# Attention, low-rank mixing and two feed-forward layers on one core: five places around single pauses of TensorE

## What was changed

Five edits, of order and of engine; no work is added or taken out. The biases of heads 4 to 7 are made by ScalarE ahead of the first pair, where VectorE made them after pairs 1 and 2. The products `up(0, 1)` and `up(0, 2)` move from behind the last values to between the last pair's transposes, and ScalarE's copy of the first sum moves with them. VectorE's first low part stands ahead of two additions. `c12(0)` and its relu stand ahead of the low parts of the third unit's weights, and ScalarE's sums of the fourth unit's weights behind a copy of sums. In a column group's first unit the last low part stands ahead of `c22`, and three sums for the way down come some steps earlier.

```diff
@@ -112,8 +112,8 @@
 WC_STORE = {p + 4: ms for p, ms in WC_AFTER.items()}
 
 SUMS = {
-    0: {(1, 2): [(3, 0), (3, 1)], (1, 3): [(2, 0)], (2, 0): [(2, 1)], (2, 1): [(2, 2), (3, 3)], (2, 2): [(2, 3)],
-        (2, 3): [(4, 0)], (6, 0): [(4, 1), (1, 0)], (6, 1): [(4, 2), (1, 1)], (6, 2): [(4, 3), (1, 2)],
+    0: {(1, 2): [(3, 0), (3, 1)], (1, 3): [(2, 0)], (2, 0): [(2, 1)], (2, 1): [(2, 2), (3, 3)], (2, 2): [(2, 3), (4, 0)],
+        (2, 3): [(4, 1)], (6, 0): [(4, 2), (1, 0)], (6, 1): [(4, 3), (1, 1)], (6, 2): [(1, 2)],
         (6, 3): [(1, 3)]},
     2: {(4, 1): [(3, 0)], (4, 2): [(2, 0)], (4, 3): [(3, 1), (2, 1)], (6, 0): [(3, 2), (2, 2)],
         (6, 1): [(3, 3), (2, 3)], (2, 0): [(4, 0)], (2, 1): [(4, 1)], (2, 2): [(4, 2)], (2, 3): [(4, 3)],
@@ -263,6 +263,7 @@
         iota_done = sem("iota_done")
         dist_done = sem("dist_done")
         blank_set = sem("blank_set")
+        bias_late = sem("bias_late")
         bias_done = sem("bias_done")
 
 
@@ -1014,6 +1015,10 @@
                 act.wait_ge(w1_sum, 4 * (u + 1))
                 act.activation(w1s[:, u, 0, S1:S4 + 1], wst[:, :, :], ACT.Copy).then_inc(w1_hi, 1)
 
+            act.wait_ge(dist_done, 1)
+            for h in range(H // 2, H):
+                act.activation(bias[:, h, :], dist[:, :], ACT.Copy,
+                               scale=-2.0 ** (-8.0 * (h + 1) / H) / SCALE).then_inc(bias_late, 1)
             step(0, 0, True)
             step(0, 1, True)
             hi_mix()
@@ -1107,6 +1112,7 @@
             keep_xt(B - 1, 2)
             hi_xs(0, 6)
             keep_pt(B - 1, 3, 2)
+            keep_p(0, 1)
             hi_xs(0, 7)
             hi_x(B - 1, 2)
             keep_tok(B - 1, 2)
@@ -1115,7 +1121,6 @@
             hi_xs(0, 4)
             w1_room(1)
             w1_hi_of(1)
-            keep_p(0, 1)
             w1_shi_of(1)
             hi_x(B - 1, 3)
             keep_p(0, 6)
@@ -1135,7 +1140,7 @@
                 if u == UNITS - 1 and g < G - 1:
                     hi_xs(g + 1, 1)
                 c21(s - 1)
-                if s + 2 < UNITS:
+                if s + 2 < UNITS and s > 1:
                     w1_shi_of(s + 2)
                 if u == 0:
                     hi_xs(g, 5)
@@ -1147,6 +1152,8 @@
                     for n in range(2):
                         hi_r(n)
                 keep_p(s, 6)
+                if s == 1:
+                    w1_shi_of(s + 2)
                 if u == UNITS - 1 and g < G - 1:
                     hi_xs(g + 1, 6)
                 if u == 0:
@@ -1340,7 +1347,9 @@
 
                 for h in (2 * i, 2 * i + 1):
                     slope = 2.0 ** (-8.0 * (h + 1) / H)
-                    dve.tensor_scalar(bias[:, h, :], dist[:, :], -slope / SCALE, None, ALU.mult).then_inc(bias_done, 1)
+                    if i < 2:
+                        dve.tensor_scalar(bias[:, h, :], dist[:, :], -slope / SCALE, None,
+                                          ALU.mult).then_inc(bias_done, 1)
                     half, d = (slice(0, TAIL), dist) if h % 2 == 0 else (slice(TAIL, P), tdist)
                     dve.tensor_scalar(tbias[half, i, :], d[half, 0:TAILKEYS], -slope / SCALE, None,
                                       ALU.mult).then_inc(bias_done, 1)
@@ -1353,10 +1362,13 @@
             biases(1)
             score(0, 0, range(AFTER_Z, NT))
             for i in range(1, PAIRS):
-                dve.wait_ge(bias_done, 4 * (i + 1))
+                dve.wait_ge(bias_done, {1: 8, 2: 12, 3: 12}[i])
+                if i == 2:
+                    dve.wait_ge(bias_late, H // 2)
                 step(0, i)
-                if i + 1 < PAIRS:
-                    biases(i + 1)
+                if i == 1:
+                    biases(2)
+                    biases(3)
             for i in range(PAIRS):
                 step(1, i)
             with dve.Fori(2, B) as b:
@@ -1529,17 +1541,17 @@
             keep_pt(B - 1, 3, 1)
             normalise(B - 1, 2)
             keep_pt(B - 1, 3, 3)
-            add_u(B - 2, 2, pt_ps)
-            sums(B - 1, 3)
-            add_u(B - 2, 3, pt_ps)
-            dve.wait_ge(xs_lo, 4)
 
             def lo_first(m):
                 dve.wait_ge(xs_hi, X0_ORDER.index(m) + 1)
                 dve.tensor_tensor(xs[:, 1, PLACE[m]], x_block(0, RAW_OF[m]), xs[:, 0, PLACE[m]],
                                   ALU.subtract).then_inc(xs_lo, 1)
 
+            dve.wait_ge(xs_lo, 4)
             lo_first(7)
+            add_u(B - 2, 2, pt_ps)
+            sums(B - 1, 3)
+            add_u(B - 2, 3, pt_ps)
             lo_first(5)
             normalise(B - 1, 3)
             w1_slow_of(1)
@@ -1548,6 +1560,8 @@
             c11(0)
             c22(0)
             w1_sum_of(2)
+            c12(0)
+            relu_b(0)
             w1_slow_of(2)
             w1_low_of(2)
             for s in range(1, NU):
@@ -1559,11 +1573,13 @@
                 last = u == UNITS - 1 and g < G - 1
                 if last:
                     lo_xs(g + 1, 1)
-                c12(s - 1)
+                if s > 1:
+                    c12(s - 1)
                 if u == 0:
                     lo_xs(g, 5)
                     lo_xs(g, 7)
-                relu_b(s - 1)
+                if s > 1:
+                    relu_b(s - 1)
                 if last:
                     x_sum(g + 1, 2)
                 if s == 1:
@@ -1586,10 +1602,10 @@
                     w1_low_of(s + 2)
                 for k in {2: [0], 3: [1], 4: [2, 3]}.get(s, []):
                     add_u(B - 1, k, bank[6:8] if k % 2 == 0 else bank[4:6])
+                if u == 0:
+                    lo_xs(g, 3)
                 if not last:
                     c22(s)
-                if u == 0:
-                    lo_xs(g, 3)
                 if u == UNITS - 2 and g < G - 1:
                     x_sum(g + 1, 3)
             r_sum(0, 3, 2)
@@ -1965,17 +1981,17 @@
             mixed = HEADROOM + (B - 2) * 2 * KD + KD
             turn(B - 1, 3, 0, mixed)
             turn(B - 1, 3, 1, mixed)
+            up(0, 1)
             turn(B - 1, 3, 2)
             turn_back(B - 1, 2)
             turn(B - 1, 3, 3)
+            up(0, 2)
             turn_x(B - 1, 2)
             pe.wait_ge(pt_third, B * PAIRS)
             pe.wait_ge(pt_kept, 3 * B * PAIRS)
             mix_up(B - 2, 2, pt_ps)
             values(B - 1, 3)
             mix_up(B - 2, 3, pt_ps)
-            up(0, 1)
-            up(0, 2)
             turn_back(B - 1, 3)
             up(0, 6)
             up(0, 5)
```

## The program it belongs to

```python
scores = np.where(mask, scale * (q @ k.T) + slopes * -abs(rel), -1e9)
attn = softmax(scores)                  # window 128, causal
x = attn @ v                            # (4, 576, 8 * 64)
u = x + ((x.T @ U) @ V).T               # mixing over positions
x = u + np.maximum(u @ w_ch1, 0.0) @ w_ch2
h = np.maximum(x @ w_in, 0.0)
u, v = h[..., :512], h[..., 512:]
v = (v - v.mean(-1)) / np.sqrt(v.var(-1) + 1e-6)
out = (u * (w_spatial @ v + b_spatial)) @ w_out
```

## Baseline

| what | value |
|---|---|
| median of three runs | 717.57 us (716.21 to 717.58) |
| profiled execution, its own time | 718.08 us |
| its span | 716.3 us |
| PE busy | 705.1 us (98%) |
| VectorE (DVE) busy | 452.4 us (63%) |
| ScalarE (ACT) busy | 339.0 us (47%) |
| GpSimd (POOL) busy | 178.9 us (25%) |
| granted clock of PE, mean | 0.998 |

### One profiled run, no edit

One profiled execution on the slowest core, in us unless ns is written; L12 is line 12 of the kernel. 1 busy time (PEld: TensorE's weight loads), 2 busy tenths in 40 slices (PEclk: granted clock), 3 DMA queues, 4 the chain that ended last, 5 costly groups with the idle time before them and its releaser, 6 DMA issues.

```text
span 716.3 us, 12975 instructions
## 1 busy us (share of the span) xinstructions
PE 705.1 (98%) x4624; PEld 659.8 (92%) x4624; DVE 452.4 (63%) x1032; ACT 339.0 (47%) x765; POOL 178.9 (25%) x183
## 2 busy tenths in 40 slices
PE   8999999999999999999999999999999999999998
PEld 5677777789999999999999999999898998998997
DVE  6979797898673274339868967976384354354341
ACT  5888788864352243234443444444352432432422
POOL 2498646510009807650050000000010100100100
PEclk9999999999999999999999999999999999999999
DMA  7659974055547856799276175468800100100101
GB/s 215 194 194 395 366 277 143 17 191 177 220 147 266 303 181 217 263 384 382 92 244 217 45 264 183 156 216 283 336 1 1 67 0 0 66 0 0 66 1 67
DMA packets 72145, 122.46 MB, mean 171 GB/s; under 512 B 4896, under 2 KB 43808, under 8 KB 71584
## 3 DMA queue, kind: packets, MB, share of 16 engines
q1 hardware_dynamic: 72096, 121.82, 49.1%
HBM read 74.29 MB, written 47.51 MB: 170 GB/s over the span
## 4 chain that ended last, share of the span: by engine, by line
PE 75%; DVE 4%; ACT 0%; issue 0%; DVEq 0%
PE bank L1917 8%; PE bank L1919 8%; PE bank L1918 8%; PE bank L1959 4%; PE bank L1961 4%; PE bank L1960 4%; PE wide L1959 3%; PE wide L1961 3%; PE wide L1960 3%; PE bank L2068 2%; PE bank L2070 2%; PE bank L2069 2%; PE bank L1884 2%; PE bank L1882 2%; PE bank L1883 2%; PE wide L1883 2%
## 5 line engine op out<-in xcount | busy, mean ns | idle before, releaser
L1917 PE MATMUL bank<-xs,w1s 128*128 128x384 f32 x336 | 113.0, 336 | 1.0 <-DVE tok L1442 0.8
L1919 PE MATMUL bank<-xs,w1s 128*128 128x384 f32 x336 | 112.3, 334 | 0.0
L1918 PE MATMUL bank<-xs,w1s 128*128 128x384 f32 x336 | 112.3, 334 | 0.0
L1075 ACT ACTIVATE rk<-tok 128x768 fp32r<-128x768 f32 x72 | 61.0, 849 | 71.3 <-PE bank L1961 32.4
L916 POOL TENSOR_TENSOR vl<-vr,vh 128x512 fp32r<-128x512 f32 x8 | 11.3, 1407 | 291.9 <-ACT vh L1200 291.9
L1053 ACT ACTIVATE sums_u<-bank 128x384 f32<-128x384 f32 x72 | 35.4, 491 | 88.7 <-PE bank L1919 88.5
L929 ACT ACTIVATE sc<-sc,mn 128x256 f32<-128x256 f32 (+1 forms) x144 | 67.0, 469 | 18.6 <-DVE mn L1260 18.4
L1959 PE MATMUL bank<-rk,w2q 128*128 128x384 f32 x208 | 69.9, 336 | 0.3 <-DVE rk L1464 0.3
L1960 PE MATMUL bank<-rk,w2q 128*128 128x384 f32 x208 | 69.5, 334 | 0.0
L1961 PE MATMUL bank<-rk,w2q 128*128 128x384 f32 x208 | 69.5, 334 | 0.0
L1917 PEld LDWEIGHTS bank<-xs,w1s 128*128 128x128 f32 x336 | 63.1, 188 | 2.7 <-issue 1.3
(11 more groups left out here) (212 smaller groups left out, 1822.1 us busy)
## 6 DMA issues: line engine op xcount, KB each, us to landing
r_scr<-tok SPq DMA_DIRECT2D x20, 768.0 KB, 3.9
tok<-r_scr SPq DMA_DIRECT2D x15, 768.0 KB, 7.1
w1raw<-w SPq DMA_DIRECT2D x32, 256.0 KB, 3.9
w2q<-w_scr SPq DMA_DIRECT2D x4, 2048.0 KB, 11.1
wc_scr<-wprep SPq DMA_DIRECT2D x12, 512.0 KB, 6.5
w_scr<-tok SPq DMA_DIRECT2D x11, 512.0 KB, 3.8
qkraw<-qk SPq DMA_DIRECT2D x16, 320.0 KB, 5.0
qkraw<-qk SPq DMA_DIRECT2D x16, 288.0 KB, 3.8
```

The lines of the kernel that those rows point to most:

```text
L1075: act.activation(rk[:, n % RING, 0], raw(g, RAW_OF[m])[:, 2 * j:2 * j + 2, :], ACT.Relu if m <= 3 else ACT.Copy).then_inc(rk_hi, 1)
L1917: pe.matmul(o, wh, ah, start=(k == 0 and m in FRESH), stop=False, skip_group_check=True)
L1918: pe.matmul(o, wl, ah, start=False, stop=False, skip_group_check=True)
L1919: last = pe.matmul(o, wh, al, start=False, stop=(k == 1), skip_group_check=True)
```

## Measured

The kernel needs nearly the same time, 0.34% less.

The changed kernel takes 714.60 us (median of 11 runs, 714.18 to 716.03) against 717.13 us for the kernel before on the same chips (11 runs, 716.21 to 717.93). The ratio is 0.9966, with an interval of 0.9957 to 0.9974: 1.9 to 3.1 us less. The forecast was 714.8 us in 713.2 to 716.2.

The account below looks back on a forecast made before the run. PE was taken to set the time, busy 705.1 of 716.3 us, so nearly every removed pause is won. 1.3 + 0.2 + 0.8 + 0.2 + 0.3 = 2.8 us, from 717.57 to 714.8 us, range 713.2 to 716.2.

Parts of the forecast that it names:

- the biases: First batch: ScalarE, idle before the first scores, makes four biases at no cost; of PE's 1.4 us pause, 1.3 us won.
- a lag of ScalarE: First batch: a little of the gain from PE's 1.4 us pause is lost to ScalarE's own lag, leaving 1.3 us.
- Two products between the last pair's transposes: Last pair: they fill pauses of 0.5 and 0.6 us, but no longer hide the xt copy; 0.2 of 1.1 us kept.
- The first quarter's sum ahead of the low parts: c12(0) ahead of the weights' low parts, where VectorE waits for ScalarE anyway: the 0.8 us pause on tok goes, 0.8 won.
- The last low part ahead of `c22`: In each of two column groups, the low part ahead of c22 wins some 0.1 us, 0.2 us together.
- The order of the r sums: The new order of these sums frees PE's 0.3 us wait on rk; 0.3 us counted as won.

## Review

### Why the time came out near the forecast, though its steps did not

The forecast was 714.8 us and 714.60 us was measured. The mechanism of the main step was right, but none of the five terms came within 0.3 us of its size, and two that were expected as gains were losses. That the errors cancelled is luck.

**The main cause is the biases.** VectorE made the last four of its bias instructions in the first batch between two pairs, two full biases and two for the tail (the last 64 positions), ahead of its copies of transposed scores; PE stood still for 1.45 us until the first copy. In the changed kernel ScalarE makes the full biases of heads 4 to 7 in its idle time before the first scores (four of 0.40 us each, from 2.5 to 3.8 us), and VectorE makes the tail ones one pair earlier. With that, this stretch of PE went from 25.06 to 23.25 us, 1.81 us less. With this edit alone the kernel took 715.62 us against 717.21 (0.9 to 2.2 us less), and with all edits but this one 716.66 us against 717.21, not clear of noise.

The forecast counted 1.3 us, taking 0.15 off the pause for a lag of ScalarE. That term was mis-sized by 0.5 us. No lag came. And the pause cost more than its row: from the last scores ahead of it to the transposes behind it 2.04 us passed (26.33 to 28.37) and in the changed kernel 0.42 (25.15 to 25.57), which is 1.62 us, and the next scores were late by another 0.16 us. Why so little work cost so much is in these rows of VectorE and GpSimd in the kernel before:

```profile
24.37 0.73 POOL L752 TENSOR_TENSOR wst<-w1raw 128x256 f32<-128x256 f32 x1
...
24.79 0.46 DVE L1343 TENSOR_SCALAR bias<-dist 128x256 f32<-128x256 f32 x1
...
25.06 0.78 POOL L753 TENSOR_TENSOR wst<-w1raw 128x256 f32<-128x256 f32 x1
...
25.18 0.78 DVE L1345 TENSOR_SCALAR tbias<-dist 64x192 f32<-64x192 f32 x1
...
25.81 0.77 POOL L755 TENSOR_TENSOR wst<-wst,w1raw 128x256 f32<-128x256 f32 x1
25.88 0.84 DVE L1343 TENSOR_SCALAR bias<-dist 128x256 f32<-128x256 f32 x1
...
26.66 0.72 POOL L757 TENSOR_TENSOR wst<-w1raw,wst 128x256 f32<-128x256 f32 x1
26.76 0.74 DVE L1345 TENSOR_SCALAR tbias<-tdist 64x192 f32<-64x192 f32 x1
...
27.53 1.29 DVE L1269 COPY pt<-bank 128x512 f32<-128x512 f32 x2
```

Between 17.18 and 18.07 us, with GpSimd idle, the same kinds of bias had taken 0.23 to 0.28 us (L1343) and 0.24 to 0.26 us (L1345). Beside GpSimd's sums the first took 0.46 us and each of the others about as long as one of those (0.72 to 0.78 us). All four took from 24.79 to 27.50 us, 2.7 us, and 0.9 us between 17.18 and 18.07: by these numbers most of the delay is this collision. The edit took it away with the work; the tail biases that VectorE still makes now stand at 16 to 17 us, where GpSimd is idle, and take 0.19 to 0.26 us. No run tells ScalarE's part from that of the earlier place; whether VectorE could have made all of them there at no cost is open.

The Trainium skill, page "SBUF — State Buffer", section "Who interferes with whom", says that VectorE and GpSimd share one pair of ports to SBUF, that one instruction holds it to its end, and that `tensor_scalar` and `copy` can be among those that ask for it. This trace agrees for the biases, 0.84 us beside 0.28 us.

**Two products between the last pair's transposes** (expected 0.2 us won) cost 0.13 us in their own stretch, 29.71 instead of 29.58 us. That the pauses of 0.44 and 0.59 us would fill, and that the products' old place would then lie open, was right. What failed is the step from there: it followed only ScalarE's queue, by which the second copy of sums should end 0.1 us later. Counted from pair 12's turn back, the copy of xt began 0.39 us later and not 0.9, yet that copy of sums ended 0.36 us later (25.38 instead of 25.02 us), since ScalarE stood for 0.70 us, and 0.36 before, until VectorE had the last pair's normalised values (xn). Shifted by the products, product 5 of the first unit also waited 0.65 us for a low part on VectorE. With that low part made earlier, PE waited for xn and for the copy of the second sum instead, and the stretch stayed at 29.70 us. With that copy earlier too, it waited for the second unit's low parts, 29.61 us. With the products and the low part put back, the stretch took 29.60 us and the next one another 0.16 us less. VectorE, busy without a break, set when the stretch could end. But 1.4 us of its busy time came with this very edit: the low part that it moved forward ran beside GpSimd and took 2.35 us, and 0.95 us where GpSimd was idle. The last pair's xn began 2.24 us after the start of the turn back that it needs, and 0.80 us after it in the kernel before, which is 1.44 us more, as much as the low part lost. So the failure is shown for this place of the low part, not for the idea of filling these pauses; no run separates the two.

**The first quarter's sum ahead of the low parts** (expected 0.8 us) gave 0.25 us, and 0.41 us with the two products at their old places (10.87 to 10.46 us). The pause of 0.82 us on `c12(0)`, the sum that empties a bank for the next unit's product 5, did go; the sum and its relu took up most of the 1.13 us for which VectorE had waited for ScalarE, of which 0.27 was left. But the step "the pause goes, so 0.8 won" left out what came next: without the pause PE met `c22(1)`, the next such sum, behind 1.1 us of low parts and stood for 0.77 us. VectorE was busy for 9.20 of the 10 us from 148 to 158. With `c22(1)` put ahead of the low parts that wait went, and the stretch took 9.67 us instead of 10.62.

**The last low part ahead of `c22`** (expected 0.2 us, 0.1 in each of two column groups) came with 0.67 us. It is the one term that was far too small. Idle rows of PE understate a pause among these products: matmuls start 0.17 us apart, but each is shown as 0.33 us long, so that a start 0.27 us later than the regular distance leaves only 0.10 us of idle time to be seen. In each of the two later column groups' first unit the kernel before had two late starts (0.14 and 0.27 us, each with 0.08 behind it), and the changed one has the first alone: 0.35 us for each group. This edit was not run by itself; the stretch is 0.7 us shorter in all six kernels that hold it and in neither of the two that do not.

**The order of the r sums** (expected 0.3 us won) lost some 0.35 us: 178.62 instead of 178.27 us on the way down, and 178.16 us with the old order put back. The step that failed is that the wait of 0.3 us for a low part (rk) was taken for something that the sums could be moved out of. The chain of the changed kernel over this place shows VectorE without a gap:

```profile
334.14 0.87 DVE tok L1497
335.00 0.87 DVE rk L1476
335.87 0.87 DVE tok L1497
336.74 0.87 DVE tok L1500
...
340.22 0.88 DVE rk L1476
...
341.14 0.44 PE bank L1975
```

L1476 makes the low parts that PE waits for, L1497 and L1500 the sums. A sum put earlier stands ahead of a low part and delays it: just ahead of these rows a low part (L1473) ended at 334.14 us, and the matmul at 334.19 us began 0.23 us late and the one behind it 0.12, as in no kernel with the old order, and the wait at the end stayed (0.25 us before, 0.23 now).

Three terms (products, `c12`, r sums) were too high, with 1.3 us expected and 0.2 us lost, and two (biases, low part) too low, with 1.5 us expected and 2.5 us measured. The touched stretches together gave 2.25 us, the runs 1.9 to 3.1 us.

### What to carry to other kernels

A pause of PE is worth its length only if the engine that caused it has time to spare right behind it: read how busy that engine is behind the pause before counting the pause as won. Here the engine that was full, VectorE, gave its time back only where work was taken off it (1.8 us) or where the product in need was served first (0.95 us for `c22(1)`, some 0.7 us with the last low parts, both by the starts of instructions). Sums put ahead of what PE needed next cost 0.35 us. PE's own work moved into its pauses gave nothing, in orders that also put VectorE beside GpSimd. So look, before an instruction of VectorE is moved, at what GpSimd does at the new place: a subtraction on SBUF took 2.35 us beside it and 0.95 us alone. Compare two traces by the starts of the same instructions, stretch by stretch: it tells parts of 0.2 us apart where the interval of whole runs was 0.6 us to either side, and it shows which stretches differ from one execution to the next whatever the kernel.

### What the runs showed of the hardware that was not expected

- VectorE's bias of 128x256 numbers took 0.28 us alone and 0.84 us while GpSimd worked on SBUF, three times as long, and its subtraction of 128x768 from SBUF 0.95 us alone and 2.35 us beside GpSimd. GpSimd's own subtraction beside that one took 2.28 us, and 1.55 us at 129.11. VectorE's two copies out of PSUM took 1.29 us together beside GpSimd's additions (in the changed kernel at 24.02 us) and 1.28 us with GpSimd idle (at 10.12 us). The Trainium skill, page "VectorE: DVE Perf Modes", section "Why PSUM operands drop a tier", says that an operand in PSUM keeps an instruction out of the mode that uses both SBUF ports; that these copies were not slowed fits it.
- One profiled execution of eight, that of the kernel before, had a granted clock of 0.89 in its first 10 us and 0.94 in the next; cut by the microsecond it is 0.50, the lower level of 1.2 GHz, from 8 to 11 us, and 1.00, the level of 2.4 GHz, before 7 and from 12 on. Before it fell PE had stood still for 0.49 us for its first input and for 1.04 us for VectorE; the second of these pauses stands in all eight traces. Eight score matmuls took 2.08 us in it at 7.69 us, 1.13 us in the changed kernel. From there to the scores of pair 1 it was 3.89 us, and 2.95 us in the changed kernel: 0.94 of the 1.2 us by which that trace was late there, and no part of the change.
